# Choice of experts in two parts, and the last half expert tile by tile

**Trace summary.** One profiled execution on the slowest core, in us unless ns is written; L12 is line 12 of the kernel. 1 busy time (PEld: TensorE's weight loads), 2 busy tenths in 40 slices (PEclk: granted clock), 3 DMA queues, 4 the chain that ended last, 5 costly groups with the idle time before them and its releaser, 6 DMA issues.

```text
span 1387.4 us, 27887 instructions
## 1 busy us (share of the span) xinstructions
PE 1370.3 (99%) x10213; PEld 1201.3 (87%) x10213; DVE 989.1 (71%) x1491; ACT 672.5 (48%) x1164; POOL 181.6 (13%) x330
## 2 busy tenths in 40 slices
PE   8999999998999999999999999999999999999999
PEld 7777777777888888899898989989898989989897
DVE  7888888865877777798766757784766687584762
ACT  6777777764666666665322324442332444142320
POOL 3222222213122222251000000200000020000000
PEclk9999999999999999999999999999999999999999
DMA  4332323214988889943131212311130322111111
GB/s 94 68 70 58 67 61 70 54 27 137 350 279 279 284 293 304 351 139 110 59 106 32 105 61 77 137 61 65 57 106 32 121 80 88 61 62 64 57 61 46
DMA packets 170165, 160.67 MB, mean 116 GB/s; under 512 B 89808, under 2 KB 122672, under 8 KB 170096
## 3 DMA queue, kind: packets, MB, share of 16 engines
q1 hardware_dynamic: 163072, 140.65, 32.4%
q0 software_dynamic: 5824, 18.83, 3.8%
q10 hardware_dynamic: 1200, 0.26, 0.1%
HBM read 143.58 MB, written 16.12 MB: 115 GB/s over the span
## 4 chain that ended last, share of the span: by engine, by line
PE 95%; DVE 2%; issue 1%; ACT 1%; DMA 0%; POOL 0%; ACTq 0%; DVEq 0%; POOLq 0%
PE front L1249 6%; PE front L1248 6%; PE front L1247 6%; PE back L834 6%; PE back L1177 6%; PE back L1178 6%; PE back L1179 6%; PE front L859 4%; PE front L1119 3%; PE front L1117 3%; PE front L1118 3%; PE back L1248 3%; PE back L1249 3%; PE back L1247 3%; PE front L877 2%; PE front L1179 2%
## 5 line engine op out<-in xcount | busy, mean ns | idle before, releaser
L1177 PE MATMUL back<-x2h,w1h 128*128 128x384 f32 x480 | 160.8, 335 | 0.2 <-DVE two L1966 0.2
L1179 PE MATMUL back<-x2h,w1l 128*128 128x384 f32 x480 | 160.5, 334 | 0.0
L1178 PE MATMUL back<-x2l,w1h 128*128 128x384 f32 x480 | 160.4, 334 | 0.0
L1249 PE MATMUL front<-dn_h,h2l 128*128 128x512 f32 x384 | 149.8, 390 | 0.0
L1248 PE MATMUL front<-dn_l,h2h 128*128 128x512 f32 x384 | 149.7, 390 | 0.0
L1247 PE MATMUL front<-dn_h,h2h 128*128 128x512 f32 x384 | 149.6, 389 | 0.0
L1525 ACT COPY one<-front 128x384 f32<-128x384 f32 x48 | 22.6, 470 | 206.8 <-PE front L1179 189.0
L789 POOL DMA_INDIRECT out<-rows,out_i x15 | 20.0, 1332 | 698.2 <-DVE rows L1958 696.3
L834 PEld LDWEIGHTS back<-vv,pt 128*64 128x64 f32 x2840 | 89.3, 137 | 13.1 <-issue 13.1
L834 PE MATMUL back<-vv,pt 128*64 128x65 f32 x2840 | 100.2, 224 | 0.0
L1841 DVE TENSOR_TENSOR w1l<-w1r,w1h 128x1024 fp32r<-128x1024 f32 x84 | 97.5, 1216 | 0.0
(11 more groups left out here) (298 smaller groups left out, 3622.0 us busy)
## 6 DMA issues: line engine op xcount, KB each, us to landing
early<-in_moe_w SPq DMA_DIRECT2D x64, 512.0 KB
ring<-in_moe_w SPq DMA_DIRECT2D x64, 512.0 KB
w1r<-in_moe_w SPq DMA_DIRECT2D x48, 512.0 KB, 3.8
dn_r<-in_moe_w SPq DMA_DIRECT2D x48, 512.0 KB, 5.8
tokens_x<-x_nat SPq DMA_DIRECT2D x16, 288.0 KB, 4.4
vv<-in_v SPq DMA_DIRECT2D x32, 128.0 KB, 2.3
raw<-in_k SPq DMA_DIRECT2D x30, 128.0 KB, 2.7
raw<-in_q SPq DMA_DIRECT2D x30, 128.0 KB, 2.6
```

What stands on the lines that cost most here:

```text
L1177: pe.matmul(to[:, 0:CH], w1h[:, w, kk, fs], x2h[:, x, kk, :], start=start and kk == 0, stop=False, skip_group_check=not start)
L1178: pe.matmul(to[:, 0:CH], w1h[:, w, kk, fs], x2l[:, x, kk, :], start=False, stop=False, skip_group_check=not start)
L1179: last = pe.matmul(to[:, 0:CH], w1l[:, w, kk, fs], x2h[:, x, kk, :], start=False, stop=kk == 1, skip_group_check=not start)
L1249: last = pe.matmul(to, h2l[:, f, ts], w2_block(dn_h, f), start=False, stop=n == KF - 1)
```

**Starting point.**

| what | value |
|---|---|
| median of 3 executions | 1392.14 us (1388.88 to 1392.37) |
| profiled execution, its own time | 1389.17 us |
| its span in the trace | 1387.4 us |
| TensorE busy | 1370.3 us (99%) |
| VectorE busy | 989.1 us (71%) |
| ScalarE busy | 672.5 us (48%) |
| granted TensorE clock, mean | 0.999 of full |
| chain that ended last | TensorE 95%, VectorE 2%, issue 1%, ScalarE 1% |
| store of one of the last tiles | 256 KB, 2.1 us from issue to landing |

**Computes.**

```python
def _moe_ref(x, w_gate, w1, w2):
    logits = x @ w_gate
    expert_idx = np.argmax(logits, axis=1)
    probs = np.exp(logits - logits.max(-1, keepdims=True))
    probs /= probs.sum(-1, keepdims=True) + 1e-09
    gate_w = probs[np.arange(N), expert_idx]
    for e in range(E):
        mask = expert_idx == e
        out[mask] = gate_w[mask, None] * (np.maximum(x[mask] @ w1[e], 0.0) @ w2[e])

def _moe2_ref(x, domain_probs, w1, w2):
    p = domain_probs / (domain_probs.sum(-1, keepdims=True) + 1e-09)
    for e in range(E):
        out += p[:, e:e + 1] * (np.maximum(x @ w1[e], 0.0) @ w2[e])
```

**Change tried.** The logits of tiles 0 to 11 and of tiles 12 to 17 lie in two PSUM banks, and the choice runs once for each part. The order of the four `pick` operations changes. The last half of the last dense expert is computed tile by tile, its last tile in two halves of 256 columns in two banks, each with its own addition and its own store.

```diff
...
 NCST = 10
 HT = NT // 2
+LATE = 12
 HR = HT * E1
 CW = (NT + 1) * E1
 SE = NS + 1
...
         x_bank = [back[0][:, 0, :], front[:, 0, :], back[0][:, 1, :], back[1][:, 1, :]]
         lg_bank = [TURN, back[1][:, 0, :]]
+        LG = [a[:, 0:n * E1].rearrange("p (t e) -> p t e", e=E1) for a, n in ((S[0][:, 0, :], LATE), (TX, NT - LATE))]
+        def lg_of(t):
+            return LG[t // LATE][:, t % LATE, :]
         def sides(j):
             return (0, SEQ) if j % 2 == 0 else (SEQ, 0)
...
                     wait(sp, s_tx, NX + t + 2)
                     sp.dma_start(rows[:, WT:WT + 2, :], yc_t[:, t + STAGE:t + WT, 0:DM]).then_inc(s_more[p + 1], 16)
                     fetch(E2 * (p + 1), 0)
-            for t in range(TF, NT):
+            for t in range(TF, NT - 1):
                 wait(sp, s_acc, 6 * E2 * NW - NT + t + 1)
                 sp.dma_start(out_t[:, t, :], rows[:, t % WT, :]).then_inc(s_fix, 16)
-            wait(sp, s_fix, 16 * (NT - TF))
+            for c in range(2):
+                wait(sp, s_acc, 6 * E2 * NW + c)
+                cs = slice(c * DM // 2, (c + 1) * DM // 2)
+                sp.dma_start(out_t[:, NT - 1, cs], rows[:, WT - 1, cs]).then_inc(s_fix, 16)
+            wait(sp, s_fix, 16 * (NT - TF + 1))
         @block.gpsimd
...
                 step(HEADS - 1, j, False, True)
             pe.wait_ge(s_bc, 9)
             pe.wait_ge(s_sel, KD + 1)
-            LG = S[0][:, 0, 0:NT * E1].rearrange("p (t e) -> p t e", e=E1)
             def turn_tile(t):
                 pe.wait_ge(s_norm, 3 * (2 * HEADS - 2 + t // QT) + t % QT // 3 + 1)
...
                 pe.wait_ge(s_lgc, q + 1)
                 for t in range(2):
-                    last = pe.matmul(LG[:, 2 * q + t, :], lgt[:, q, t * P:(t + 1) * P], sel[:], start=True, stop=True)
+                    last = pe.matmul(lg_of(2 * q + t), lgt[:, q, t * P:(t + 1) * P], sel[:], start=True, stop=True)
                 last.then_inc(s_lg, 1)
             turn_tile(0)
...
             logits_t(NT // 2 - 1)
             for q in range(NT // 2 - 3, NT // 2):
                 gather_logits(q)
-            pe.wait_ge(s_oh, 1)
+            pe.wait_ge(s_oh, 2)
             pe.wait_ge(s_upto, 4)
             ohf = oh[:].rearrange("p t e -> p (t e)")
             pe.matmul(S[0][:, 0, 0:CW], lower_r[:], ohf, start=True, stop=False)
...
                         last = pe.matmul(to, h2l[:, f, ts], w2_block(dn_h, f), start=False, stop=n == KF - 1)
                         if n == KF - 1:
                             last.then_inc(s_o, 1)
+            def last_half(q):
+                pe.wait_ge(s_hl, HB + 16 * q + 16)
+                for t, c, width, bank in ((0, 0, DM, acc_bank[0]), (1, 0, DM, acc_bank[1]), (2, 0, DM // 2, acc_bank[2]), (2, DM // 2, DM // 2, bank_a[0])):
+                    ts, to = slice(CH + t * P, CH + (t + 1) * P), bank[:, 0:width]
+                    if c > 0:
+                        pe.wait_ge(s_acc, 6 * q + 3)
+                    for n in range(KF):
+                        f = n // 2 + n % 2 * (KF // 2)
+                        wh, wl = (w2_block(w, f)[:, c:c + width] for w in (dn_h, dn_l))
+                        pe.matmul(to, h2h[:, f, ts], wh, start=n == 0, stop=False)
+                        pe.matmul(to, h2h[:, f, ts], wl, start=False, stop=False)
+                        last = pe.matmul(to, h2l[:, f, ts], wh, start=False, stop=n == KF - 1)
+                    last.then_inc(s_o, 1)
             def expert(p, e):
...
                     pe.wait_ge(s_y, NX)
                 else:
                     pe.wait_ge(s_acc, 6 * q)
-                down_half(q, 1, 0, KF)
+                if isinstance(e, int) and q == E2 * NW - 1:
+                    last_half(q)
+                else:
+                    down_half(q, 1, 0, KF)
             for p in range(NW):
                 expert(p, 0)
...
                     take_logits(q - 2)
                     take_logits(q - 1)
             take_logits(NT // 2 - 1)
-            act.wait_ge(s_ge, 1)
+            act.wait_ge(s_ge, 2)
             act.activation(rt[2][:], rt[1][:], ACT.Exp).then_inc(s_ge, 1)
             act.wait_ge(s_cb, 1)
             act.copy(cb[:, 0, :], S[1][0:HR, 0, 0:1].to_broadcast([HR, P])).then_inc(s_cba, 1)
...
                 dve.wait_ge(s_r, mark(ins))
-            def wide(x):
-                return x.rearrange("p (t o) -> p t o", o=1).to_broadcast([P, NT, E1])
+            def over_e(x):
+                return x.rearrange("p (t o) -> p t o", o=1).to_broadcast([P, x.shape[1], E1])
             def over_t(x):
                 return x.rearrange("p (o e) -> p o e", o=1).to_broadcast([P, NT, E1])
...
             dve.wait_ge(s_mix, 5)
             dve.wait_ge(s_edge, 6)
             dve.wait_ge(s_bc, 7)
+            def choice(ts, lg):
+                chain(dve.tensor_reduce(rs[0][:, ts], lg, AX.X, ALU.max))
+                dve.tensor_tensor(dif[:, ts, :], lg, over_e(rs[0][:, ts]), ALU.subtract).then_inc(s_ge, 1)
+                chain(dve.tensor_tensor(val[:, ts, :], lg, over_e(rs[0][:, ts]), ALU.is_equal))
+                chain(dve.tensor_tensor(first[:, ts, :], val[:, ts, :], desc[:, ts, :], ALU.mult))
+                chain(dve.tensor_reduce(rs[1][:, ts], first[:, ts, :], AX.X, ALU.max))
+                dve.tensor_tensor(oh[:, ts, :], first[:, ts, :], over_e(rs[1][:, ts]), ALU.is_equal).then_inc(s_oh, 1)
+            dve.wait_ge(s_lg, LATE // 2)
+            choice(slice(0, LATE), LG[0])
             dve.wait_ge(s_lg, NT // 2)
-            lg = S[0][:, 0, 0:NT * E1].rearrange("p (t e) -> p t e", e=E1)
-            chain(dve.tensor_reduce(rs[0][:], lg, AX.X, ALU.max))
-            dve.tensor_tensor(dif[:], lg, wide(rs[0][:]), ALU.subtract).then_inc(s_ge, 1)
-            chain(dve.tensor_tensor(val[:], lg, wide(rs[0][:]), ALU.is_equal))
-            chain(dve.tensor_tensor(first[:], val[:], desc[:], ALU.mult))
-            chain(dve.tensor_reduce(rs[1][:], first[:], AX.X, ALU.max))
-            dve.tensor_tensor(oh[:, 0:NT, :], first[:], wide(rs[1][:]), ALU.is_equal).then_inc(s_oh, 1)
-            dve.wait_ge(s_ge, 2)
+            choice(slice(LATE, NT), LG[1])
+            dve.wait_ge(s_ge, 3)
             chain(dve.tensor_reduce(rs[2][:], gex[:], AX.X, ALU.add))
             chain(dve.tensor_scalar(rs[3][:], rs[2][:], 1e-9, None, ALU.add))
             dve.wait_ge(s_cb, 1)
...
             mine = oh[:, 0:NT, :].bitcast(F32)
             rank, keyed = val, first
-            dve.wait_ge(s_oh, 1)
+            dve.wait_ge(s_oh, 2)
             dve.wait_ge(s_pre, 1)
             counted = mark(dve.tensor_scalar(cnt_i[:], S[0][:, 0, NT * E1:CW], float(P - 1), None, ALU.add))
             ranked = mark(dve.tensor_tensor(rank[:], S[0][:, 0, 0:NT * E1].rearrange("p (t e) -> p t e", e=E1), mine, ALU.mult))
...
             def over_n(x):
                 return x.rearrange("p (t o) -> p t o", o=1).to_broadcast([P, HT, NXE])
-            first_pick = mark(dve.tensor_tensor(pick[:, 0:HT, 1, :], over_n(rs[8][:, 0:HT]), col[:, 0:HT, :], ALU.is_equal))
-            dve.wait_ge(s_r, first_pick)
-            dve.tensor_tensor(pick[:, 0:HT, 0, :], pick[:, 0:HT, 1, :].bitcast(F32), over_n(tok[:, 0:HT]), ALU.mult).then_inc(s_pick, 1)
-            other_pick = mark(dve.tensor_tensor(pick[:, HT:NT, 1, :], over_n(rs[8][:, HT:NT]), col[:, HT:NT, :], ALU.is_equal))
-            dve.wait_ge(s_r, other_pick)
-            dve.tensor_tensor(pick[:, HT:NT, 0, :], pick[:, HT:NT, 1, :].bitcast(F32), over_n(tok[:, HT:NT]), ALU.mult).then_inc(s_pick, 1)
+            halves = (slice(0, HT), slice(HT, NT))
+            picked = [mark(dve.tensor_tensor(pick[:, ts, 1, :], over_n(rs[8][:, ts]), col[:, ts, :], ALU.is_equal)) for ts in halves]
+            for ts, n in zip(halves, picked):
+                dve.wait_ge(s_r, n)
+                dve.tensor_tensor(pick[:, ts, 0, :], pick[:, ts, 1, :].bitcast(F32), over_n(tok[:, ts]), ALU.mult).then_inc(s_pick, 1)
             for a in range(HT // 3):
                 ts = slice(HT + 3 * a, HT + 3 * a + 3)
                 dve.tensor_tensor(hot[:, ts, :], row[:].rearrange("p (o m) -> p o m", o=1).to_broadcast([P, 3, P]),
...
             for i in range(6):
                 x_rest(0, i)
-            def add_up(p, e, half):
+            def add_up(p, e, half, which=range(3)):
                 i = 2 * (E2 * p + e) + half
                 if p > 0 and e == 0:
                     dve.wait_ge(s_out, 16 * WT * p)
-                for t in range(3):
+                for t in which:
                     dve.wait_ge(s_o, 3 * i + t + 1)
                     at = 3 * half + t
                     tt = WT * p + at
...
             for p in range(NW):
                 for e in range(E2):
                     expert(p, e)
-            add_up(NW - 1, E2 - 1, 1)
+            add_up(NW - 1, E2 - 1, 1, (0, 1))
+            for c in range(2):
+                dve.wait_ge(s_o, 3 * (2 * E2 * NW - 1) + 3 + c)
```

(2 more changed lines are left out.)

**After the run.** Run time stayed within half a per cent, down by 0.14%.

| | before | after |
|---|---|---|
| median of 18 executions of each | 1390.46 us (1388.6 to 1392.8) | 1388.37 us (1387.33 to 1392.02) |
| ratio, with its 95% interval | | 0.9986 (0.998 to 0.9993) |
| profiled execution: time, span | 1389.17, 1387.4 us | 1387.66, 1385.9 us |
| TensorE busy | 1370.3 us | 1370.5 us |

The change gains 0.14% by this comparison, between 1.0 and 2.8 us.

A forecast was written before the change was run, and what follows sets the result against it. It took TensorE to bound the kernel from the first gathered rows to the last matmul; 0.8 us off choice and pick and 0.3 off the tail made 1.1 us off, predicted 1390.6 us, range 1387.3 to 1392.9.

The forecast's parts named there:

- The choice: Behind the last logits, six VectorE operations cover 48 values in place of 144, about 0.1 us less each: 0.6 us off.
- The pick operations: In pick, both equalities first fill the wait before the product; the one-hots behind begin about 0.2 us earlier.
- The tail: At the end: narrow matmuls add 0.3 us, halved last addition saves 0.3, smaller last store 0.3; together 0.3 us off.
- TensorE sets the pace behind the choice, so the shift goes through: From the first gathered rows to the last matmul TensorE runs nearly without a gap, so time off the choice stays off.
- the weight stream: Rival in the sparse experts: it sets their pace, not TensorE, losing the earlier start; near 1393.0 us, no own chance.
- the sum: Ahead of the gathered rows: the choice's 0.6 us and the pick operations' about 0.2 us, together 0.8 us off.

The follow-up runs named there:

- the tail alone: Kernel before with only the last half expert tile by tile and its last tile in column halves, choice and pick unchanged; ratio 1.0002 (0.9992 to 1.0011).

**Why the prediction was right.**

The kernel became 0.14% faster (ratio 0.9986, 0.998 to 0.9993; in a second comparison 0.9996, 0.9987 to 1.0005), because the stretch from the last logits to the end became shorter: 1068.91 us in the profiled execution against 1070.54, 1.6 us, of which some 1.3 stay when four executions of either kind are averaged. The main cause is the choice of experts, which had waited with idle VectorE for all 18 tiles' logits: made for twelve tiles in that idle time, it took 0.60 us less behind the last logits, in every execution with this edit alike. The prediction was about 1.1 us off and within 0.3% with a chance of 0.91; it held. That the time lies in the range of 1387.3 to 1392.9 us says little, since the unchanged kernel, at 1388.6 to 1392.8 us, lies in it too; what bears the prediction out are the steps below.

- **The choice (said: 0.6 us off).** Right. From the first operation behind the last logits to TensorE's matmul on the one-hot it took 1.94 us before and 1.34 after, and 1.64 when twelve tiles, not six, were left behind the logits. The price goes with the values, 0.05 us per operation for every 48 of them (the prediction had said 1 ns a value), as long as the early part ends before the last logits. With 16 tiles in it the early part itself became the queue, and that stretch counted from the last logits matmul grew from 3.45 to 4.61 us, worse than the 4.16 before.
- **The pick operations (said: about 0.2 us off).** Right: 1.50 to 1.26 us, and 1.25 with this edit alone.
- **The tail (said: 0.3 us added by narrow matmuls, 0.3 off the addition, 0.3 off the store).** Right in each term. From a fixed addition before the last half to the end: 19.56 us before, 19.24 after, 19.24 with the tail alone. TensorE's last matmul starts 0.42 us later, but its record is 0.11 shorter (0.28 against 0.39), which makes 0.31; the addition is 0.48 in place of 0.75 us; from its end to the span's end it is 2.12 in place of 2.49. The sum is 0.31 - 0.27 - 0.37, or 0.33 us off, against 0.32 measured. Keeping tile by tile order but the last tile at full width gives 19.50: the order brings 0.06, all of it in the store (2.43), and the column halves 0.26. The Trainium skill, "DMA: Bandwidth & Descriptors", section "Anatomy of one DMA", splits the time of a transfer that GpSimd issues into about 2 us that don't depend on its size and its bytes over 436 GB/s. An estimate from that page for 128 KB less is 0.30 us. These stores are issued by SyncE, and the traces agree with the slope (2.43 to 2.12, 0.31 us).
- **TensorE sets the pace behind the choice, so the shift goes through.** Right on the average, and not to be seen in a single execution. From the list of rows to the last expert's second half, four executions with the old choice and four with the new took 1037.5 us in the mean, both, so neither the weight stream nor anything else took the gain back; but single ones took 1037.0 to 1038.3 us. From the first turned rows to the last matmul it was 1047.19 us before and 1047.52 after, where the narrow matmuls alone put the last one 0.42 us later.
- **What the sum left out.** Three more steps of the choice were shorter in the profiled pair: VectorE's start behind the last logits by 0.11 us (2.11 against 2.22 us, as in the other executions in which the clock had not fallen by then; cause open), the two matmuls on the counts by 0.16 (0.59 against 0.75 us from their start to VectorE's next operation), and the wait for the gathered rows by 0.13 (6.28 against 6.41, in executions that scatter from 6.19 to 7.03). The second is TensorE's clock, which falls to half in the choice in every profiled execution, at some time between 318.7 and 324.4 us. With the same choice as after and the last tile in full width, an execution in which it fell early paid 0.64 us more. A second fall, in 8 of 13 executions, meets the 30 idle transposes that TensorE runs while it waits for the gathered rows; in two executions they took 6.0 us and more in place of 3.5 and held up the rows, which had been turned after 6.4 us before, until 6.8 and 7.0 us behind their list. Averaged over four profiled executions of either kind (old choice and pick; new choice and pick, split after twelve tiles) the stretch up to the last expert's second half is 1050.98 and 1050.04 us: 0.94 us off, near the 0.8 of the sum. With the tail's 0.32 this makes 1.3 us.
- **The level.** The prediction of 1390.6 us was 2.2 us above the measured 1388.37, twice the gain that it forecast. Its weak step is the base, which it does not name: 1.1 us off the median of three executions of the kernel before (1392.14 us) would be 1391.0, not 1390.6. Eighteen executions of that kernel gave 1390.46, and 1.1 us off that would have been 1389.4.
- **The 2.1 us between the medians** are more than the path gives. A second comparison gave 1.4 us. The unchanged kernel scatters over 4.2 us by itself (18 executions), and one source of it was seen: in three of the profiled executions score matmuls in the first 12 us ran at about half pace (1.03 to 1.11 us in place of 0.61 to 0.64), and the last logits began at 318.9 to 320.3 us in place of 316.9 to 317.6. That this is also what lies behind the rest of the difference was not shown.

**What to carry to other kernels.**

Where an engine idles for a full set of inputs, let it do the part that is already there, but size that part to end before the last input comes; beyond that the early part turns into the queue. At the very end of a kernel, halving the last piece pays when the last addition and the last store shrink by more than the narrower matmuls add. For changes below 0.1%, compare stretches between fixed instructions, not spans or medians: here steps of VectorE alone repeat to 0.01 us while whole executions scatter over 3.5 to 4.2 us. Such stretches must be short: one of 1037 us between fixed instructions still scattered by 1.3 us. Work that is put into a wait only to keep an engine busy can outlast the wait when the clock falls.

**What the runs showed of the hardware.**

- Within the first 12 us TensorE's matmuls can run at about half pace in one execution and at full pace in another (64x448: 1.08 against 0.61 us), while the granted clock reads 1.00 in both.
- The time at which the clock falls in the choice differs from execution to execution by some 3 us (1.7 to 5.0 us after TensorE begins its last logits group). In four of 13 executions it fell before TensorE had any gap there, and ten transposes (1.1 us) put in the gap did not keep it up.
- Thirty idle transposes took 3.47 us at the full clock and 6.28 us when it had fallen, and then ended after the data that TensorE was waiting for had come.
- From the addition's end to the span's end a store of 128 KB takes 2.12 us and one of 256 KB 2.43, both with nothing issued in the 2 us before; 256 KB as the third store within 2 us takes 2.49.
